# Second MLP's output layer: features on the partitions of the sums instead of tokens

**Profiler page.** One profiled execution on the slowest core, in us unless ns is written; L12 is line 12 of the kernel. 1 busy time (PEld: TensorE's weight loads), 2 busy tenths in 40 slices (PEclk: granted clock), 3 DMA queues, 4 the chain that ended last, 5 costly groups with the idle time before them and its releaser, 6 DMA issues.

```text
span 989.9 us, 14700 instructions
## 1 busy us (share of the span) xinstructions
PE 930.9 (94%) x5392; PEld 789.9 (80%) x5392; DVE 897.6 (91%) x1027; ACT 655.4 (66%) x820; POOL 161.0 (16%) x124
## 2 busy tenths in 40 slices
PE   5588999999999999999997879999999999999997
PEld 5566788778788778878775669999999999999996
DVE  5889999999999999998888798999999999999995
ACT  3448878888787887787878774565555555655552
POOL 4552232222222222223222200000000000000000
PEclk8769999999999999999999999999999999999999
DMA  6662222222322322210222221010010010000000
GB/s 188 195 161 56 57 65 49 56 65 59 95 49 49 104 49 69 76 41 17 81 96 79 80 74 55 1 63 2 1 64 1 1 65 1 31 2 1 33 1 32
DMA packets 40055, 56.01 MB, mean 57 GB/s; under 512 B 5168, under 2 KB 29744, under 8 KB 39984
## 3 DMA queue, kind: packets, MB, share of 16 engines
q1 hardware_dynamic: 39984, 55.07, 20.4%
HBM read 36.18 MB, written 9.44 MB: 46 GB/s over the span
## 4 chain that ended last, share of the span: by engine, by line
PE 75%; DVE 7%; ACT 6%; issue 5%; DMA 3%; POOL 2%; SPq 1%; DVEq 0%; ACTq 0%; POOLq 0%
PE PS L356 12%; PE PS L357 11%; PE PS L358 11%; PE PS L383 7%; PE PS L385 7%; PE PS L384 6%; PE PS L375 5%; PE PS L377 5%; PE PS L376 5%; PE PS L334 2%; PE PS L320 2%; DVE T L728 1%; PE PS L292 1%; DMA LD<-akq 1%; DVE T L718 1%
## 5 line engine op out<-in xcount | busy, mean ns | idle before, releaser
L356 PE MATMUL PS<-X,WH 128*128 128x512 f32 x576 | 232.9, 404 | 14.6 <-DVE T L689 11.7
L358 PE MATMUL PS<-X,WL 128*128 128x512 f32 x576 | 228.3, 396 | 0.0
L357 PE MATMUL PS<-X,WH 128*128 128x512 f32 x576 | 227.9, 396 | 0.0
L508 ACT ACTIVATE GH<-T 128x1024 fp32r<-128x1024 f32 x96 | 101.6, 1058 | 126.6 <-DVE T L728 126.4
L172 POOL TENSOR_TENSOR T<-T 128x512 f32<-128x512 f32 x96 | 125.1, 1304 | 364.4 <-DVE T L718 156.5
L356 PEld LDWEIGHTS PS<-X,WH 128*128 128x128 f32 x576 | 109.5, 190 | 41.9 <-issue 21.3
L383 PE MATMUL PS<-WH,GH 128*128 128x384 f32 x384 | 130.3, 339 | 7.3 <-issue 5.8
L385 PE MATMUL PS<-WH,GL 128*128 128x384 f32 x384 | 130.2, 339 | 0.0
L384 PE MATMUL PS<-WL,GH 128*128 128x384 f32 x384 | 129.7, 338 | 0.0
L358 PEld LDWEIGHTS PS<-X,WL 128*128 128x128 f32 x576 | 109.1, 189 | 23.8
L357 PEld LDWEIGHTS PS<-X,WH 128*128 128x128 f32 x576 | 109.6, 190 | 19.0
(11 more groups left out here) (65 smaller groups left out, 1430.0 us busy)
## 6 DMA issues: line engine op xcount, KB each, us to landing
LD<-akq SPq DMA_DIRECT2D x48, 192.0 KB, 3.5
X<-XA SPq DMA_DIRECT2D x48, 144.0 KB, 2.7
T<-w SPq DMA_DIRECT2D x16, 384.0 KB, 6.6
LD<-w SPq DMA_DIRECT2D x16, 384.0 KB, 3.0
LD<-akq SPq DMA_DIRECT2D x48, 96.0 KB, 2.2
V<-v SPq DMA_DIRECT2D x24, 192.0 KB, 3.4
x<-XO SPq DMA_DIRECT2D x6, 768.0 KB, 3.8
QK<-x SPq DMA_DIRECT2D x6, 768.0 KB, 5.0
```

The lines of the kernel that those rows point to most:

```text
L356: e.matmul(h, WH[:, f, wk], XH[:, b, k, :], start=k == 0, stop=False)
L357: e.matmul(h, WH[:, f, wk], XL[:, b, k, :], start=False, stop=False)
L358: last = e.matmul(h, WL[:, f, wk], XH[:, b, k, :], start=False, stop=k == KT - 1)
```

**Starting point.**

- time, median of 3 runs: 987.88 us (987.13 to 990.36)
- profiled execution, its own time: 991.62 us
- its span in the trace: 989.9 us
- TensorE matmuls, busy: 930.9 us (94%), 5392 instructions
- VectorE, busy: 897.6 us (91%)
- ScalarE, busy: 655.4 us (66%)
- mean granted TensorE clock: 0.971 of full speed

**Reference program.**

```python
for t in range(S):                      # attention
    state = alpha[:, :, t, :, None] * state + k[t] (outer) v[t]
    y[:, :, t] = q[t] @ state
...
h = x @ w_in                            # first MLP
g = (a0 + a1*h + a2*h**2 + a3*h**3) / (1 + |b0|*|h| + |b1|*h**2 + 1e-6)
x = g @ w_out
...
h = x @ w_in                            # second MLP
g = h * tanh(log1p(exp(h)))
y = g @ w_out
```

**Modification.**

`block_out` treats both MLPs alike: 128 x 128 pieces of the output weights are the stationary operand, the hidden features of 512 tokens are the moving one, and the sums are three banks of 128 features by 512 tokens. The copy to `XO` and the store follow that layout. The result lies feature by token in device memory, and the host's reordering has a transposition more.

```diff
-NT = TILE // P
...
-                e.dma_start(out[t0:t0 + TILE, :].rearrange("(a p) n -> p a n", p=P),
-                            XO[:, :].rearrange("p (a n) -> p a n", a=NT)).then_inc(S["y_out"], 16)
+                e.dma_start(out[:, t0:t0 + TILE].rearrange("(a p) n -> p a n", p=P),
+                            XO[:, :].rearrange("p (a n) -> p a n", a=KT)).then_inc(S["y_out"], 16)
...
-                if m == 0:
-                    for j in range(KT):
-                        wj = slice(KT * P + j * P, KT * P + (j + 1) * P)
-                        e.matmul(bank[j], WH[:, f, wj], GH[:, b, :], start=start, stop=False)
-                        e.matmul(bank[j], WH[:, f, wj], GL[:, b, :], start=False, stop=False)
-                        last = e.matmul(bank[j], WL[:, f, wj], GH[:, b, :], start=False, stop=stop)
-                else:
-                    wo = slice(KT * P, WCH)
-                    for j in range(NT):
-                        t = slice(j * P, (j + 1) * P)
-                        o = bank[j][:, 0:D_MODEL]
-                        e.matmul(o, GH[:, b, t], WH[:, f, wo], start=start, stop=False)
-                        e.matmul(o, GH[:, b, t], WL[:, f, wo], start=False, stop=False)
-                        last = e.matmul(o, GL[:, b, t], WH[:, f, wo], start=False, stop=stop)
+                for j in range(KT):
+                    wj = slice(KT * P + j * P, KT * P + (j + 1) * P)
+                    e.matmul(bank[j], WH[:, f, wj], GH[:, b, :], start=start, stop=False)
+                    e.matmul(bank[j], WH[:, f, wj], GL[:, b, :], start=False, stop=False)
+                    last = e.matmul(bank[j], WL[:, f, wj], GH[:, b, :], start=False, stop=stop)
...
-                e.activation(XO[:, :].rearrange("p (a n) -> p a n", a=NT), PS[:, 0:NT, 0:D_MODEL],
+                e.activation(XO[:, :].rearrange("p (a n) -> p a n", a=KT), PS[:, 0:KT, :],
                              ACT.Copy, scale=-1.0).then_inc(S["out_copied"], 1)
...
-    out = nc.dram_tensor("y", (TOKENS, D_MODEL), F32, kind="ExternalOutput").ap()
+    out = nc.dram_tensor("y", (D_MODEL, TOKENS), F32, kind="ExternalOutput").ap()
...
-    y = r.results[0]["y"].reshape(TOKENS // STEP, STEP, D_MODEL)[:, ::-1, :]
+    y = r.results[0]["y"].T.reshape(TOKENS // STEP, STEP, D_MODEL)[:, ::-1, :]
```

**Outcome.** Faster: a run takes 0.87% less time than it did.

| | before | after |
|---|---|---|
| time, median | 987.90 us (987.13 to 990.36, 4 runs) | 979.67 us (978.00 to 981.38, 4 runs) |
| ratio, 95% interval | | 0.9913 (0.9888 to 0.9937) |
| span of the profiled execution | 989.9 us | 977.6 us |
| TensorE matmuls | 5392 | 5104 |
| second MLP in the trace: first output matmul to the end | 397.2 us (from 592.71) | 387.95 us (from 589.65) |

The medians differ by 8.2 us; by the ratio the kernel is faster by 0.87% (0.63 to 1.12%). The spans differ by 12.3 us, but 3.1 us of that stand ahead of the second MLP's first output matmul, where both kernels do the same work. The second MLP itself is shorter by 9.2 us.

What follows compares the result with a forecast made beforehand. The prediction took TensorE's time per block to bound the second MLP. A saving of 0.055 to 0.06 us per block over 96 blocks, about 5.5 us, gave 982.5 us, with a range of 979.8 to 987.8 us.

Steps and rivals of the forecast that it cites:

- TensorE sets the pace of this half: Second MLP: TensorE is busy all of a 50 us stretch, VectorE 47 us, so TensorE's time per block sets the time.
- the new output layer would step nearly like the first MLP's: Second MLP's output layer: nine matmuls take 2.05 us against 2.10 to 2.11, saving 0.055 to 0.06 us per block.
- The step that failed: Second MLP's input layer: its 0.231 us step beside the output layer means some of the output layer's advantage may not carry over.
- The sum counted 96 blocks: Second MLP: the saving of 0.055 to 0.06 us per block counts over 96 blocks, about 5.5 us in all.
- VectorE would not become the limit: Second MLP: VectorE has about half a microsecond spare per pair of blocks, and the change asks for 0.12 of it.
- The end of the kernel was to gain 0.1 us: End of the kernel: the output layers of the last two blocks shrink by 0.1 us.
- The way to the other side: Second MLP's output layer: nine matmuls at 0.235 us take 2.115 us, no saving, about 988.5 us; no chance of its own.

**Why the time fell by more than was predicted.**

The main cause: with every matmul of the second MLP's blocks 512 columns long, TensorE, which set the pace there, took 4.080 us per block, where with lengths of 384 and 512 by turns it had taken 4.187 us. Of the 0.107 us, 0.040 us are the fixed 13.3 ns of each of three matmuls fewer. The other 0.067 us are a slip behind every change of length, and it disappears with the changes. Over the 89 blocks for which both layers run in turn that is 9.5 us; the traces show 9.2 us from the first output matmul to the end of the last input layer. The first of these blocks saved nothing: it ran in part at the 1.2 GHz level of the clock (a granted clock of 0.50) in both kernels, and took 6.62 us before and 6.78 us after. The medians of the timed runs differ by 8.2 us; the part ahead of the second MLP, in which the traces scatter by 5.5 us, is in them.

That the length is the cause and not the operands' roles was shown from both sides. With features stationary as before, but nine matmuls of 512 columns (a quarter of the tokens is left out, the columns per block are the same), the kernel took 979.0 us. With weights stationary as after, but twelve of 384 columns (again without a quarter of the tokens), it took 989.6 us. The kernel before took 989.8 us beside both. That it is the mixing was shown by a kernel in which all matmuls of these blocks had 384 columns: 173.3 ns a step, no slip, with more instructions per time than before. And with the changes of length halved, the slip per block halved, from 67 to 33 ns. The time of that kernel (989.05 us) can't be told from that of the kernel before beside it (989.43 us), since at the borders of the tiles it waited for the copy of the sums. So the halving is shown by the trace alone. What in TensorE makes the slip stays open.

The prediction was 982.5 us with a range of 979.8 to 987.8 us; the measured 979.67 us lies 0.1 us outside. That is less than the scatter of the runs (978.0 to 981.4 us), so on which side of the bound it fell is chance; that a term was missing shows in the steps of the trace. Point by point:

- That TensorE sets the pace of this half and that a block must be read by steps between starts, not by durations, was right.
- That the new output layer would step nearly like the first MLP's (0.226 us there), and gain about 0.06 us per block, was right and slightly low: the prediction took 2.05 us instead of 2.10 to 2.11, and it is 2.04 instead of 2.107.
- The step that failed is the one on the input layer, whose matmuls alternate with those of the output layer. Its 0.231 us steps were taken as a given of this half of the kernel and as a reason to discount the gain. They were an effect of the 384-column matmuls. The untouched layer went from 2.080 to 2.040 us, and this term of 0.040 us per block, 3.6 us over 89 blocks, was missing in the sum. The comparison was at hand: in the first MLP of the kernel before, an input layer right behind an output layer, both of 512 columns, took 2.04 us (from 412.05 to 414.09 us).
- The sum counted 96 blocks. The last seven output layers stand behind the last input layer, where TensorE waits for VectorE, so that 89 blocks count. At 0.0575 us each that is 0.4 us less, an error the other way and a small one.
- That VectorE would not become the limit was right; its wait per pair of blocks fell from 0.55 to 0.35 us. By estimate, a saving of another 0.35 us per pair would use it up.
- The end of the kernel was to gain 0.1 us. After the last input matmul both kernels need 22.1 to 22.2 us, since VectorE's last pairs and the wait for them stand there; the gain is 0.06 us.
- The way to the other side, output matmuls stepping by 0.235 us, didn't happen: in each layer of the changed kernel nine steps take 2.040 us, 0.2267 us each.

**What to carry to other kernels.**

Where TensorE is the limit, read the step between starts by place in the loop body and compare it with the columns at the granted clock: a constant rest is a fixed cost per matmul, a rest that varies by place points at what stands ahead of it. For the same number of columns prefer the longest matmuls (512 columns here), and the same length throughout a loop; which operand is stationary made no difference in itself. A change to one group of instructions can speed up its untouched neighbour, so a neighbour's odd step is a question to ask before the sum, not a constant.

**What the runs showed of the hardware.**

- A stream of back-to-back matmuls, each with its own weight load, stepped by 120.0, 173.3 and 226.7 ns for 256, 384 and 512 columns at the 2.4 GHz level: the columns and 13.3 ns each time. The Trainium skill, on the page "TensorE: Matmul & The Clock Gate", section "Back-to-back issue gap", gives about 131 ns for a sustained stream of 512 columns and N / 2.4 + 2.5 ns for the isolated gap. Neither agrees with these matmuls: the steps are longer by 96 and by 11 ns. The measurement decides.
- After a change from 512 to 384 columns the next six matmuls lost 27 ns together, after a change from 384 to 512 the next nine lost 40 ns. With two layers of one length behind each other, the eighteen of 384 and the nine of 512 columns that followed lost nothing. Between 256 and 512 columns both changes together cost 20 ns (a block of 4.220 us, with 18 x 120.0 and 9 x 226.7 ns undisturbed). With features stationary in one layer and weights in the other, but 512 columns in both, nothing was lost (a block of 4.080 us). What in the engine makes this slip was not found; the runs exclude the operands' roles and the number of instructions per time, and show where and how long it acts.
